# A 28-stage attention pipeline under the softplus layer, with rotating banks, weights split in place and attention's products last in each slot

### Which function is being tuned?

```python
# q, k, v, a_re, a_im: (2, 8, 768, 48)
mag = sqrt(a_re*a_re + a_im*a_im); scale = minimum(mag, 0.999) / (mag + 1e-06)
for t in range(S):
    new_re = ar * S_re - ai * S_im
    new_im = ar * S_im + ai * S_re
    S_re, S_im = (new_re + einsum('bhd,bhe->bhde', k[:, :, t], v[:, :, t]), new_im)
    y[:, :, t] = einsum('bhd,bhde->bhe', q[:, :, t], S_re)
x = y as 1536 tokens x 384
h = x @ w_in                                             # 384 x 2048
x = (maximum(h, 0) + log1p(exp(-abs(h)))) @ w_out        # 2048 x 384
p = domain_probs / (domain_probs.sum(-1) + 1e-09)
for e in range(4):
    out += p[:, e] * (maximum(x @ w1[e], 0) @ w2[e])     # 384 x 1024, 1024 x 384
```

### Which lines change?

The attention pipeline has 28 stages and 28 slots ahead of the first tile; outputs() comes four slots after hidden(). In the steps of a slot, VectorE takes the absolute value of the newest tile first, ScalarE takes exp and ln before it rounds the older tile, and TensorE takes attention after outputs(). Attention's stages are spread anew: a step and its consumer on another engine mostly stand one stage apart, the second chunk's transposes come seven stages after the first's (in the first pair three), growth factors have a buffer of their own, the absolute phase is taken on VectorE, and the state product comes before the outputs. The three attention banks are used in rotation; in the first pair the second chunk uses the hidden banks. A weight piece is loaded straight into the memory of its low part (w_raw lies where wl lies) and split there; its load waits until the last tile that used it is done.

```diff
-LAG = 3
-LEAD = 24
-SPAN = 24
+LAG = 4
+LEAD = 28
+SPAN = 28
...
-    if j < 3:
-        return j - LEAD
-    if j < 6:
-        return j - 3 + 9 - LEAD
     if j < RING:
-        return j - RING
+        return (2, 3, 4, 5, 6, 8, 9, 16, 17, 18, 19, 20, 21, 22, 23, 24)[j] - LEAD
     e, f = divmod(j - RING, NF)
-    return (S_TILES - RING + LAG + 1 + 2 * f, S_TILES + LAG + 1 + 2 * f, S_TILES + 26 + f, S_TILES + 50 + f)[e]
+    return (S_TILES - RING + LAG + 2 + f, S_TILES + LAG + 1 + f, S_TILES + 27 + f, S_TILES + 51 + f)[e]
+def turn_stage(p, c):
+    return 15 if c == 0 else 18 if p == 0 else 22
...
+        w_raw = sb("w_raw", [P, RING, PIECE], F32, raw)
+        raw.close()
         wl = sb("wl", [P, RING, PIECE], F32R, main)
-        stg = sb("stg", [P, 2, PIECE], F32, main)
...
+        def bank_of(p, i, c=0):
+            return (h_bank if p == 0 and c else x_bank)[(p + i) % 3]
...
             def piece(j):
-                if j > 1:
-                    sy.wait_ge(w_lo, j - 1)
-                sy.dma_start(stg[:, j % 2, 0:KC * P]...
+                if j >= RING:
+                    sy.wait_ge(o_done, last_tile(j - RING) + 1)
+                sy.dma_start(w_raw[:, j % RING, 0:KC * P]...
...
# GpSimd: k factors
-                if s in (12, 13):
+                if s in (14, 15):
...
# ScalarE, order in a slot
-                if 0 < g <= S_TILES:
-                    hi_of(g - 1)
                 (x2 of the finished pair)
+                if 0 <= g < S_TILES:
+                    (exp and ln of tile g)
+                if 0 < g <= S_TILES:
+                    hi_of(g - 1)
                 (Relu of an expert tile)
                 for p, s in stages_at(g):
                     attention(p, s)
                 (weight pieces)
-                if 0 <= g < S_TILES:
-                    (exp and ln of tile g)
...
# VectorE, phase
-                if s == 8:
+                if s == 10:
                     (theta)
+                if s == 11 and p:
                     (row_p)
-                if s == 10:
+                if s == 12:
                     (round, frac, and now absf)
# VectorE, q factors
-                for c, s0 in ((0, 12), (1, 15)):
+                for c in range(B):
+                    if s == 14 + 2 * c:
# VectorE, order in a slot
             for g in range(-LEAD, TILES):
+                if 0 <= g < S_TILES:
+                    minus_abs(g)
                 if 0 < g <= S_TILES:
                     add_relu(g - 1)
                 (x2_lo)
                 for p, s in stages_at(g):
                     attention(p, s)
-                if 0 <= g < S_TILES:
-                    minus_abs(g)
...
# TensorE: prefix product of the phase
-                if s == 9:
+                if s == 12:
...
# TensorE: one chunk, five stages from turn_stage on
+                for c in range(B):
+                    if turn_stage(p, c) <= s <= turn_stage(p, c) + 4:
+                        chunk(p, c, s - turn_stage(p, c))
+            def chunk(p, c, step):
+                if step == 0:  (transposes tq0, tq1, tk0)
+                if step == 1:  (transpose tk1, scores of four heads)
+                if step == 2:  (state product kv, scores of the other four heads)
+                if step == 3:  (outputs y)
+                if step == 4:  (transposes of y)
...
# TensorE, order in a slot
                 if g >= 0 and not ahead:
                     hidden(g)
-                for p, s in stages_at(g):
-                    if s in (16, 20):
-                        y_turn(p, (s - 16) // 4)
-                    attention(p, s)
                 if 0 <= g < S_TILES and g % SF == LAG:
                     hidden(g + 1)
                 if g >= LAG:
                     outputs(g - LAG)
+                for p, s in stages_at(g):
+                    attention(p, s)
```

More of the change, by code:

```diff
@@ L100, in build @@
         att = ExitStack()
-        b_ar, b_ai, b_q, b_k, b_v, t0, t1, t2, t3 = [sb(n, [P, B, DM], F32, att) for n in (
-            "b_ar", "b_ai", "b_q", "b_k", "b_v", "t0", "t1", "t2", "t3")]
+        b_ar, b_ai, b_q, b_k, b_v, t0, t1, t2, t3, growth = [sb(n, [P, B, DM], F32, att) for n in (
+            "b_ar", "b_ai", "b_q", "b_k", "b_v", "t0", "t1", "t2", "t3", "growth")]
         qp = sb("qp", [P, H, 2, D], F32, att)
@@ L157, in build @@
         loaded_c, w_hi, w_lo = sem("loaded_c"), sem("w_hi"), sem("w_lo")
-        loaded_w = [sem(f"loaded_w{i}") for i in range(2)]
+        loaded_w = [sem(f"loaded_w{i}") for i in range(RING)]
         h_ready, e_in, e_exp, e_log, h_read, g_hi, g_lo, ge_lo, o_done = (sem(n) for n in (
@@ L196, in second_of, with last_tile @@
             return w[:, j % RING, KC * P:PIECE]
+        def last_tile(j):
+            if j < RING:
+                return (PAIRS - 1) * SF + j
+            e, f = divmod(j - RING, NF)
+            return S_TILES + (e * NTB + NTB - 1) * NF + f
+        def bank_of(p, i, c=0):
+            return (h_bank if p == 0 and c else x_bank)[(p + i) % 3]
         def expert_of(k):
@@ L445, in attention @@
                     sy.dma_start(cst[:], consts).then_inc(loaded_c, 16)
-                if s == 2 and p == 0:
+                if s == 3 and p == 0:
                     load(b_k, kn, 0, "ld_k")
@@ L449, in attention @@
                     load(b_v, vn, 0, "ld_v")
-                if s == 7 and p + 1 < PAIRS:
+                if s == 9 and p + 1 < PAIRS:
                     wait(sy, "tan", p + 2)
                     load(b_ai, ai, p + 1, "ld_ai")
-                if s == 9 and p + 1 < PAIRS:
+                if s == 11 and p + 1 < PAIRS:
                     wait(sy, "theta", p + 2)
                     load(b_ar, ar, p + 1, "ld_ar")
-                if s == 11 and p + 1 < PAIRS:
+                if s == 13 and p + 1 < PAIRS:
                     wait(sy, "frac", 2 * p + 2)
                     sy.dma_start(row_p[FIRST:FIRST + 1, :, :], t0[LAST:LAST + 1, :, :]).then_inc(done["end_p"], 16)
-                if s == 16 and p + 1 < PAIRS:
+                if s == 17 and p + 1 < PAIRS:
                     wait(sy, "k_im", 2 * p + 2)
@@ L463, in attention @@
                     load(b_q, qn, p + 1, "ld_q")
-                if s == 20 and p + 1 < PAIRS:
-                    wait(sy, "kv", 2 * p + 2)
+                if s == 26 and p + 1 < PAIRS:
+                    wait(sy, "y", 2 * p + 2)
                     load(b_v, vn, p + 1, "ld_v")
@@ L481, in _ @@
                     attention(p, s)
-                while next_piece < PIECES and piece_slot(next_piece) <= g + 2:
+                while next_piece < PIECES and (next_piece < RING and g >= 3 - LEAD or piece_slot(next_piece) <= g + 2):
                     piece(next_piece)
@@ L591, in attention @@
                         wait(act, "sin", before(p))
-                        wait(act, "absf", before(p))
+                        wait(act, "absf", 2 * p)
                         if p:
@@ L620, in attention @@
                         act.activation(t2[:, cs, :], b_ar[:, cs, :], ACT.Abs).then_inc(done["absre"], 1)
-                if s == 5:
+                    for c in range(B):
+                        b_l = bank_of(p - 1, 9 + c)
+                        wait(act, "sum_l", 2 * p + c + 1)
+                        act.copy(row_l[FIRST:FIRST + 1, c, :], b_l[LAST:LAST + 1, 0:DM]).then_inc(done["end_l"], 1)
+                        act.activation(t3[:, c, :], b_l[:, 0:DM], ACT.Exp).then_inc(done["exp_l"], 1)
+                        wait(act, "k_e", before(p))
+                        act.activation(growth[:, c, :], b_l[:, 0:DM], ACT.Exp, scale=-1.0).then_inc(done["exp_nl"], 1)
+                if s == 7:
                     for cs, n in parts(p):
@@ L626, in attention @@
                         act.activation(t1[:, cs, :], t1[:, cs, :], ACT.Exp, scale=-1.0).then_inc(done["rden0"], 1)
[L627 to L634, removed]
+                if s == 9:
                     trig()
@@ L655, in attention @@
                     natlog()
-                for c, s0 in ((0, 13), (1, 17)):
-                    n = 2 * p + c + 1
+                for c in range(B):
+                    n, u, s0 = 2 * p + c + 1, 11 * c, turn_stage(p, c)
                     if s == s0:
@@ L662, in attention @@
                             act.copy(qt[:, 4 * hh:4 * hh + 4, :].rearrange("p h t -> p (h t)"),
[L663 to L664 removed]
+                                     bank_of(p, u + hh, c)[0:2 * D, :]).then_inc(done[f"qt{hh}"], 1)
+                    if s == s0 + 3:
                         wait(act, "y", n)
[L666 to L667 removed]
+                        act.copy(ys, bank_of(p, u + 7, c)[:, 0:DM]).then_inc(done["ys"], 1)
+                    if s == s0 + 4:
                         wait(act, "yt", n)
[L669 removed]
+                        act.copy(xh[:, :, tok(p, c)], rows(bank_of(p, u + 8, c)[:, 0:DM])).then_inc(done["xh"], 1)
             def hi_piece(j):
[L672 to L682, removed]
```

(140 more changed lines are left out.)

139 lines of the change are left out of this document (29 added, 110 removed).

### Where does the old version spend its time?

The page is one execution under the profiler, slowest core; times in us unless marked ns, Lnnn a source line. Parts: engine busy times, 40 slices in busy tenths (PEclk is TensorE's granted clock), DMA queues, the critical chain, the costliest instruction groups (busy, mean ns, idle before and its releaser), DMA issues.

```text
span 923.8 us, 11143 instructions
## 1 busy us (share of the span) xinstructions
PE 767.3 (83%) x4436; PEld 677.0 (73%) x4436; DVE 338.5 (37%) x560; ACT 351.2 (38%) x629; POOL 255.8 (28%) x201
## 2 busy tenths in 40 slices
PE   1474795599469856974899999999999999999995
PEld 0353794499459856973899988888888888888884
DVE  5575354435434453454343322212222221221222
ACT  6457346524554544456346622213211221111110
POOL 3746314311431043132325621204301440110110
PEclk9976798779679878987899999999999999999998
DMA  4352100010100010010001222203200220000111
GB/s 142 119 152 71 36 18 18 18 35 18 33 20 18 18 34 18 19 52 0 1 1 41 64 81 62 64 1 97 75 0 1 64 74 1 11 12 1 46 35 37
DMA packets 41489, 37.16 MB, mean 40 GB/s; under 512 B 2808, under 2 KB 39896, under 8 KB 41432
## 3 DMA queue, kind: packets, MB, share of 16 engines
q1 hardware_dynamic: 41432, 36.39, 13.1%
HBM read 33.98 MB, written 2.38 MB: 39 GB/s over the span
## 4 chain that ended last, share of the span: by engine, by line
PE 67%; ACT 14%; DVE 10%; issue 7%; DMA 1%; POOL 1%; SPq 0%; DVEq 0%; ACTq 0%; POOLq 0%
PE h_bank L1027 9%; PE h_bank L1028 9%; PE h_bank L1029 9%; PE x_bank L1061 7%; PE x_bank L1055 7%; PE x_bank L1052 7%; DVE t L719 3%; ACT sp L711 2%; PE o_s L1052 2%; PE x_bank L1001 2%; PE o_s L1055 2%; PE o_s L1061 2%; PE x_bank L946 2%; PE x_bank L966 2%; ACT sp L709 2%
## 5 line engine op out<-in xcount | busy, mean ns | idle before, releaser
L1027 PE MATMUL h_bank<-xh,wl 128*128 128x256 f32 (+1 forms) x576 | 200.5, 348 | 24.3 <-DVE sp L844 23.3
L1028 PE MATMUL h_bank<-xl,wh 128*128 128x256 f32 (+1 forms) x576 | 198.6, 345 | 0.0
L1029 PE MATMUL h_bank<-xh,wh 128*128 128x256 f32 (+1 forms) x576 | 198.2, 344 | 0.0
L888 DVE SCALAR_TENSOR_TENSOR gel<-h_bank,geh 128x512 fp32r<-128x512 f32 x96 | 66.3, 691 | 286.7 <-ACT geh L702 286.7
L702 ACT ACTIVATE geh<-h_bank 128x512 fp32r<-128x512 f32 x96 | 57.3, 598 | 299.4 <-PE h_bank L1029 299.4
L556 POOL TENSOR_TENSOR gl<-sp,gh 128x256 fp32r<-128x256 f32 x96 | 76.1, 793 | 303.9 <-ACT gh L688 303.9
L1027 PEld LDWEIGHTS h_bank<-xh,wl 128*128 128x128 f32 x576 | 114.6, 199 | 38.9 <-issue 14.6
L551 POOL TENSOR_TENSOR wl<-stg,wh 128x768 fp32r<-128x768 f32 x48 | 89.6, 1869 | 173.2 <-ACT wh L676 173.2
L1028 PEld LDWEIGHTS h_bank<-xl,wh 128*128 128x128 f32 x576 | 114.7, 199 | 11.4 <-issue 0.3
L1029 PEld LDWEIGHTS h_bank<-xh,wh 128*128 128x128 f32 x576 | 114.5, 199 | 11.2
L844 DVE SCALAR_TENSOR_TENSOR sp<-h_bank,sp 128x256 f32<-128x256 f32 x96 | 40.7, 424 | 158.0 <-ACT sp L711 158.0
(11 more groups left out here) (93 smaller groups left out, 1086.0 us busy)
## 6 DMA issues: line engine op xcount, KB each, us to landing
stg<-weights SPq DMA_DIRECT2D x96, 192.0 KB, 2.6
share<-shares SPq DMA_DIRECT2D x12, 256.0 KB, 3.8
b_ai<-im_rows SPq DMA_DIRECT2D x5, 384.0 KB, 3.2
b_ar<-re_rows SPq DMA_DIRECT2D x5, 384.0 KB, 3.3
b_k<-k_rows SPq DMA_DIRECT2D x5, 384.0 KB, 3.1
b_q<-q_rows SPq DMA_DIRECT2D x5, 384.0 KB, 3.2
b_v<-v_rows SPq DMA_DIRECT2D x5, 384.0 KB, 3.3
out_t<-acc SPq DMA_DIRECT2D x8, 192.0 KB, 2.4
```

Of the source, the lines that this page charges most:

```text
L888: dve.scalar_tensor_tensor(gel[:, g % NG, :], h_bank[g % NH][:], 0.0, geh[:, g % NG, :].bitcast(F32), ALU.max, ALU.subtract).then_inc(ge_l ...
L1027: pe.matmul(dst, w_l[:, k, :], xh[:, k, cols], start=k == 0, stop=False)
L1028: pe.matmul(dst, w_h[:, k, :], xl[:, k, cols], start=False, stop=False)
L1029: mm = pe.matmul(dst, w_h[:, k, :], xh[:, k, cols], start=False, stop=k == KC - 1)
```

### How long did it take before?

| | before |
|---|---|
| time, median of 3 | 925.06 us (924.09 to 928.53) |
| profiled execution | 925.62 us, span 923.8 us |
| TensorE busy (matmul) | 767.3 us (83%) |
| VectorE / ScalarE / GpSimd busy | 338.5 / 351.2 / 255.8 us |
| mean granted TensorE clock | 0.916 |
| chain that ended last | TensorE 67%, ScalarE 14%, VectorE 10%, issue 7% |

### Did it help?

The kernel now needs 4.6% less time.

The changed kernel takes 883.4 us (median; 882.6 to 884.3) against 925.3 us before: a ratio of 0.9542, 95% interval 0.9515 to 0.9569, 42 us saved. The profiled execution has a span of 880.7 us (923.8 before), TensorE busy 762.3 us and a mean granted clock of 0.934 (0.916).

A forecast was written before the change was run, and what follows sets the result against it. The prediction took TensorE to be held up in the softplus layer by attention for the next pair. Its sum was 925 - 70 (waits) - 25 (clock) + 15 (new waits) + 12 (experts) = 857 us, range 830 to 892.

The forecast's parts named there:

- 15 us taken back by new waits: Softplus layer: waits on attention steps inside a slot and longer in-order work of ScalarE and VectorE take back about 15 us.
- the expert phase: Expert blocks: Relu waits for outputs() of the same slot, 1.1 us at each of eleven block ends, 12 us lost.
- The waits: Softplus layer: about 70 of TensorE's 98.6 us of waits on the next pair's attention steps go.
- the clock: Softplus layer: fuller TensorE raises its clock; 57 us at 0.80 would be 46 at 1.00, half over five pairs about 25 us.
- the prologue: Ahead of the first tile: even, as it gains four stages but loses the two-buffer staging of weights.
- 70 us of 98.6 go, 15 come back: Softplus layer: about 70 of TensorE's 98.6 us of attention waits go; in-slot waits and longer in-order work return about 15.
- The way to the other side: Softplus: attention's in-slot waits stall VectorE and ScalarE, tiles keep their pace, expert stalls add: about 935 us; slower 0.03.

### Why the prediction held, and where its terms were off

The forecast was 857 us (830 to 892) from 925: 70 us of TensorE's waits gone, 25 us by a higher clock, 15 us taken back by new waits, 12 us lost in the expert phase, prologue even. Measured: 883.4 us, in the range, with 42 us saved where 68 were forecast. The waits missed by 6 us, the clock by 11 and the prologue by 9, all to the same side, and about half of the gain came from an order that the forecast gave no price. So the range was wide enough, but that it held doesn't confirm the account behind it.

**The main cause.** The softplus stretch fell from 437.5 to 374.8 us, and two halves of the change carry that about equally. One is the order of the tile's steps on VectorE and ScalarE. Before, VectorE passed a tile's absolute value on last in a slot and began the next slot with the sum that needs that tile's ln: it stood 158.0 us for ln, and attention behind it stood too. With the absolute value first it works on the new tile while ScalarE takes ln, and that wait is 6.5 us; part of it moved, since VectorE now stands 53.7 us for hidden products (2.0 before). Put back alone, this order cost 32.6 us (916.0 us); the orders alone on the old kernel, TensorE's among them, saved 29 us (896.0 us). The other half is the attention pipeline: with the old tile order in place, the time from TensorE's phase product of the second pair (the one that sums its phases over a chunk) to the last tile still fell from 437.5 to 408.3 us, against 408.0 with the orders alone and 374.8 with both. Pair by pair the two add: 85.0 to 87.7 us a pair before, about 78 with either, 70 with both. The orders alone took TensorE's wait for a hidden bank and most of that for the phase product (35.4 to 9.5 us); the waits before the transposes stayed with them (43.4 us in the stretch, 43.9 before) and fell with the new stages (29.6 us with the old tile order). The Trainium skill (PSUM — Partial Sum Buffer, Engine vs sequencer instructions) calls the queues of ScalarE, VectorE and GpSimd "strict FIFO"; the trace agrees, as the wait for ln went from 158.0 to 3.3 us by the orders alone.

**The waits.** The step "70 us of 98.6 go, 15 come back", 55 net, was nearly right: idle of TensorE in the stretch fell by 49 us, from 97.8 to 48.6. Behind the first tile the waits for the phase product, a hidden bank and the transposes fell from 93.3 to 35.1 us, 58 us, and about 9 us came new (6.4 before the other prefix product, 5.1 before hidden products that need a pair's attention output, less 2.6 before outputs()). But the prediction leaned on the spacing of stages, named ScalarE's and TensorE's order only in passing and VectorE's not at all; spacing and order gave about half each. The transposes kept 30.8 us in the stretch against 43.9 before. One reason can be read from the trace: a spacing of one stage is one slot, and on VectorE slots can start 0.7 to 1.8 us apart. In this timeline after (start, duration, operation, idle before) ScalarE loads a table and takes sine and cosine, VectorE waits 2.85 us for the cosine to make qp (q times its factors) and TensorE 1.87 us to transpose it, though each step stands one stage ahead of the next:

```profile
235.70 1.28 ACT L599 ACT_TABLE_LOAD   x1
...
237.00 0.84 ACT L661 ACTIVATE t<-t 128x768 f32<-128x768 f32 x1
237.75 0.92 ACT L663 ACTIVATE t<-t,cst 128x768 f32<-128x768 f32 x1
...
238.70 0.56 DVE L840 TENSOR_TENSOR qp<-b_q,t 128x384 f32<-128x384 f32 x1 [2.85 <-ACT t L663]
239.18 0.55 DVE L842 TENSOR_TENSOR qp<-b_q,t 128x384 f32<-128x384 f32 x1
...
239.78 1.08 PE L948 MATMUL x_bank<-cst,qp 128*96 128x128 f32 x8 [1.87 <-DVE qp L842]
```

**The clock** was mis-sized: 25 us forecast, and TensorE's busy time for the same work fell by 13.8 us (339.2 to 325.4). The estimate took 57 us of work at a mean clock of 0.80, from a window of 75 us that is shorter than a pair (84 to 88 us), as 11 us lost, 55 in five pairs, and half of that (27.5, entered as 25) as won. But the whole stretch had a higher mean, 0.85, and a mean counts TensorE's waits too: of 128.2 us at 1.2 GHz in the stretch before, TensorE was busy for 77.3, after for 44.3 of 56.2. Hidden products follow each other in 0.21 us at the lower level and in 0.12 at the upper, so, as an estimate, all 77.3 us cost 33 us, not 55, and the 33 us at the lower level that went are worth 14, near the 13.8 measured.

**The prologue** is the term that failed outright: called even, it grew by 8.7 us. From 72 us on VectorE's steps for the second pair took up to 2.44 us against 0.96, side by side with GpSimd's splitting of weight pieces. With five pieces split behind the first tile instead, VectorE was busy 57.7 us up to the first tile in place of 65.0, the first tile came at 82.5 in place of 89.7 us and the kernel took 878.5 us. TensorE's clock is not the cause: ahead of the first tile it was 0.69 as changed and 0.85 with TensorE's order put back, where the first tile came at 90.3 us all the same. The Trainium skill (SBUF — State Buffer, Who interferes with whom) says that VectorE and GpSimd share a port pair under an exclusive lock, and that a VectorE instruction with two SBUF inputs contends with a GpSimd instruction that reads SBUF. The trace agrees: the product of two inputs that started at 79.20 us, beside a GpSimd step from 78.31 to 80.82, ended at 81.64, 0.82 us after that step, where it takes 0.96 us alone.

**The expert phase** was right in mechanism: with LAG 4 (outputs() four slots behind hidden()) and four buffers for a tile's high and low part (geh and gel), Relu waits for outputs() of its own slot, and at a block's end what follows runs in series. 12 us were forecast and 11.3 measured, 1.07 us at ten of eleven blocks and 1.16 at the first. That the size came so close is partly luck, as 3.4 us in series against 2.5 us covered gives 0.9 us a block, 10 in all, and not the 1.1 that was entered. A fifth pair of buffers alone gave 12.3 us back (871.1 us), LAG 3 alone 14.8 us (868.6 us). So LAG 4 cost its whole price here and bought nothing in the softplus stretch, which was 370.5 us with LAG 3 and 374.8 with LAG 4.

**The way to the other side** (attention's waits inside a slot stall VectorE and ScalarE and the tiles keep their pace) did not come. Where TensorE runs attention in the slot hardly matters: with its order put back the kernel took 885.0 us.

What stays open: inside the attention half, the stages, the rotating banks, the reordered products of a chunk, the buffer for growth factors and the absolute phase on VectorE were not separated from each other; inside the other half, VectorE's order and ScalarE's were not. Weights split in place can't carry the gain of the second to fourth pair, as no piece moves there, and LAG is ruled out by the run with LAG 3.

### What carries over to other kernels?

In a pipeline over in-order engines, let each engine begin a slot with the step that feeds another engine, and do the step that consumes the answer after it; that order alone was worth about 30 us of 925 here. Count the distance between a step and its consumer in microseconds of the shortest slots, not in stages (this is read from a timeline; no run tried a wider spacing). When a lag grows by one, grow every ring that the lag passes through with it. Place side work on GpSimd where VectorE isn't on the critical chain.

### What did the hardware show beyond what was expected?

VectorE operations of one and of two sources at 128x768 in float32, 0.55 and 0.96 us alone, took 2.16 to 2.44 us beside GpSimd's two-source operations, and five of GpSimd's pieces ahead of the first tile cost 7.2 us of prologue. TensorE's mean granted clock in the stretch rose as its idle time fell, but not in proportion: 0.85 with 97.8 us idle before, 0.88 with 77.8 us (the new orders on the kernel before), 0.92 with 69.8 us (the tile order put back) and 0.92 with 48.6 us (the full change). What the clock costs is better read from TensorE's busy time at the lower level, in the same order 77.3, 69.1, 59.5 and 44.3 us, than from the mean.
